# A fused attention, routing and expert kernel: order of the third token group at the end of attention, and how the first two slots' rows are loaded

## The diff under test

At the end of the last pair, ScalarE does `soft(2)` ahead of the last turned copy and the copy-out of tile T-2. VectorE does `logits` of group 2 ahead of its last turned copy, and `place(2)` between `normalise` of T-2 and `normalise` of T-1. TensorE does `ranks(2)` between the two last turnings. The quads of the first two slots are issued on two queues: quads 0 and 2 by ScalarE, 1 and 3 by SyncE, each after its own wait for the scatters. The row numbers of these two slots are read into registers once `rows_ready` is set, ahead of that wait. SyncE's loads stand ahead of its raw weight chunks of expert 1. For all other slots the order is as before.

```diff
@@ -404,6 +404,12 @@
     x2_bank = [ps_o[:, :], ps_t[:, 0:512], ps_t[:, 512:1024]]
     ps_b = [ps_s[0][:, 0:512], ps_s[0][:, 512:1024], ps_s[1][:, 0:512]]
 
+    def quad_load(eng, par, row, g):
+
+        quad = slice(g * (P // Q), (g + 1) * (P // Q))
+        eng.dma_start(xg[quad, par, :].rearrange("i (a m) -> i a m", a=Q),
+                      x_slots[bass.ds(row, P), g * P:g * P + P].rearrange("(a i) m -> i a m", a=Q)).then_inc(xg_loaded[par], 16)
+
     with nc.Block() as block:
 
         @block.sync
@@ -484,6 +490,14 @@
                 for n in range(CHUNKS):
                     sp.wait_ge(split_done, e * CHUNKS + n - RING + 1)
                     load_raw(n % 2, chunk(n))
+
+            sp.wait_ge(rows_ready, 1)
+            first_rows = [sp.value_load(slot_row[0:1, i:i + 1], min_val=0, max_val=E * REGION - P) for i in range(2)]
+            sp.wait_ge(gaps_zeroed, 16)
+            sp.wait_ge(scattered, 16 * 2 * NT)
+            for i in range(2):
+                for g in range(1, Q, 2):
+                    quad_load(sp, i, first_rows[i], g)
 
             with sp.Fori(1, E) as e:
                 stream(e, lambda n: expert_chunk(e, n))
@@ -797,9 +811,9 @@
                             m, _, u = back(n, par, t - 2)
                             o_out(m, u, False)
                 if last:
+                    soft(2)
                     turned_out(n, par, T - 1, 1, ps_s[1])
                     o_out(n, T - 2, last)
-                    soft(2)
                     o_out(n, T - 1, last)
                     soft(3)
 
@@ -811,15 +825,15 @@
             act.wait_ge(diff_ready, 1)
             act.activation(wts[:, 1, :], diff[:], ACT.Exp).then_inc(act_route, 1)
 
-            def load_xg(i, par):
-
-                row = act.value_load(slot_row[0:1, bass.ds(i, 1)], min_val=0, max_val=E * REGION - P)
+            def slot_rows(i):
+                return act.value_load(slot_row[0:1, bass.ds(i, 1)], min_val=0, max_val=E * REGION - P)
+
+            def load_xg(i, par, row, quads=range(Q)):
+
                 if has(i, 2):
                     act.wait_ge(x_turned, i - 1)
-                for g in range(Q):
-                    quad = slice(g * (P // Q), (g + 1) * (P // Q))
-                    act.dma_start(xg[quad, par, :].rearrange("i (a m) -> i a m", a=Q),
-                                  x_slots[bass.ds(row, P), g * P:g * P + P].rearrange("(a i) m -> i a m", a=Q)).then_inc(xg_loaded[par], 16)
+                for g in quads:
+                    quad_load(act, par, row, g)
 
             def xT_hi_out(i, par):
                 act.wait_ge(x_turned, i + 1)
@@ -840,15 +854,16 @@
                 act.dma_start(y_slots[bass.ds(i * P, P), :], y_sb[:, par, :]).then_inc(y_stored[par], 16)
 
             act.wait_ge(rows_ready, 1)
+            first_rows = [slot_rows(i) for i in range(2)]
             act.wait_ge(gaps_zeroed, 16)
             act.wait_ge(scattered, 16 * 2 * NT)
-            load_xg(0, 0)
-            load_xg(1, 1)
+            for i in range(2):
+                load_xg(i, i, first_rows[i], range(0, Q, 2))
             xT_hi_out(0, 0)
-            load_xg(2, 0)
+            load_xg(2, 0, slot_rows(2))
             xT_hi_out(1, 1)
             relu(0)
-            load_xg(3, 1)
+            load_xg(3, 1, slot_rows(3))
 
             def act_slot(i, half, par, y, nxt):
                 hT_hi_out(i - 1)
@@ -856,7 +871,7 @@
                     xT_hi_out(i + 1, 1 - par)
                 relu(i)
                 if not isinstance(i, int) or i + 3 < SLOTS:
-                    load_xg(i + 3, 1 - par)
+                    load_xg(i + 3, 1 - par, slot_rows(i + 3))
                 if y:
                     store_y(i - 2, par)
 
@@ -1068,8 +1083,8 @@
                     pv(n, half, par, T - 2, False, last)
                     pv(n, half, par, T - 1, False, last)
                     turn_o(n, T - 2, last)
+                    ranks(2)
                     turn_o(n, T - 1, last)
-                    ranks(2)
                     ranks(3)
 
             pe.wait_ge(consts, 5)
@@ -1397,16 +1412,16 @@
                 if last:
                     turned_out(n, T - 2, 1)
                     normalise(n, T - 3, last)
+                    logits(*GROUPS[2])
                     turned_out(n, T - 1, 0)
-                    logits(*GROUPS[2])
                     add_noise(2)
                     best(2)
                     which(2)
                     choose(2)
                     normalise(n, T - 2, last)
+                    place(2)
                     normalise(n, T - 1, last)
                     logits(*GROUPS[3])
-                    place(2)
                     add_noise(3)
                     best(3)
                     which(3)
```

## The program it belongs to

```python
# q, k, v: [2, 8, 768, 64]; bucketed attention, then a top-2 expert layer over 1,536 tokens, then a rational layer
q_bucket = sum(((q @ proj) > 0) * 2 ** arange(6)); k_bucket = the same of k
scores = where(q_bucket == k_bucket, q @ k.T / 8, -1e9)
attn = softmax(scores) @ v
x = attn.transpose(0, 2, 1, 3).reshape(1536, 512)

noisy = x @ w_gate + log1p(exp(x @ w_noise)) * noise        # [1536, 8]
top2, top2_w = the two best experts of each token, softmax of their two values
for e in range(8):                                          # w1[e]: 512 x 1024, w2[e]: 1024 x 512
    out[tokens of e] += weight * (relu(x[tokens of e] @ w1[e]) @ w2[e])

h = out @ w_in                                              # 512 x 2048
g = (a0 + a1*h + a2*h**2 + a3*h**3) / (1 + |b0*h| + |b1|*h**2 + 1e-6)
return g @ w_out                                            # 2048 x 512
```

## Where the time went without the edit

| | before |
| --- | --- |
| time, median of 3 runs | 986.96 us (984.72 to 989.23) |
| the profiled execution's own time | 987.53 us |
| its span | 985.7 us |
| PE busy | 915.6 us (93%) |
| DVE busy | 584.6 us (59%) |
| ACT busy | 495.8 us (50%) |
| POOL busy | 451.2 us (46%) |

### One profiled run, no edit

One profiled execution on the slowest core, in us unless ns is written; L12 is line 12 of the kernel. 1 busy time (PEld: TensorE's weight loads), 2 busy tenths in 40 slices (PEclk: granted clock), 3 DMA queues, 4 the chain that ended last, 5 costly groups with the idle time before them and its releaser, 6 DMA issues.

```text
span 985.7 us, 17793 instructions
## 1 busy us (share of the span) xinstructions
PE 915.6 (93%) x5505; PEld 789.2 (80%) x5506; DVE 584.6 (59%) x1232; ACT 495.8 (50%) x886; POOL 451.2 (46%) x361
## 2 busy tenths in 40 slices
PE   6899999999963999999999999997599999999998
PEld 5788888888852888888888888885489999999997
DVE  7689888899774222322222222221499877877775
ACT  3677787777640222222222222220377777777775
POOL 5633353335444536545644446500767554453222
PEclk9999999999985999999999999999699999999999
DMA  9963454253326768967868587813621100110000
GB/s 203 265 208 91 121 133 124 82 126 88 138 103 203 243 211 265 289 211 236 277 212 253 184 276 239 264 61 118 215 63 65 50 28 22 53 43 0 33 1 32
DMA packets 88148, 143.63 MB, mean 146 GB/s; under 512 B 15522, under 2 KB 47778, under 8 KB 87586
## 3 DMA queue, kind: packets, MB, share of 16 engines
q1 hardware_dynamic: 46450, 72.19, 24.8%
q0 software_dynamic: 19328, 54.53, 17.2%
q10 hardware_dynamic: 22320, 16.26, 5.6%
HBM read 123.30 MB, written 19.66 MB: 145 GB/s over the span
## 4 chain that ended last, share of the span: by engine, by line
PE 69%; DVE 12%; issue 5%; DMA 5%; POOL 3%; SPq 2%; ACT 2%; ACTq 0%; another core or an unknown queue 0%; DVEq 0%; POOLq 0%
PE ps_s L1107 18%; PE ps_o L1132 17%; PE ps_s L1175 13%; PE ps_t L1161 6%; DVE mx L1266 4%; PE ps_m L1161 3%; PE ps_s L1161 3%; PE ps_s L1118 3%; DMA q_in<-in_q 2%; PE ps_t L989 2%; PE ps_o L1002 1%; DVE tile_t L1243 1%; DVE qm L1256 1%; DMA k_in<-in_k 1%; SPq L433 1%
## 5 line engine op out<-in xcount | busy, mean ns | idle before, releaser
L555 POOL TENSOR_TENSOR w_r<-raw,w_r 128x1024 f32 (+1 forms) x72 | 171.4, 2398 | 109.9 <-DMA raw<-in_moe_w 47.9
L1107 PE MATMUL ps_s<-w_r,xT 128*128 x744 | 179.9, 398 | 17.0 <-DVE xT L1480 17.0
L1132 PE MATMUL ps_o<-w_r,hT 128*128 x744 | 175.6, 392 | 2.6 <-DVE hT L1484 2.6
L1107 PEld LDWEIGHTS ps_s<-w_r,xT 128*128 128x128 f32 x744 | 139.4, 191 | 45.3 <-issue 17.2
L1132 PEld LDWEIGHTS ps_o<-w_r,hT 128*128 128x128 f32 x744 | 140.7, 189 | 32.2 <-issue 2.8
L1175 PE MATMUL ps_s<-w_r,g_r 128*128 128x512 f32 x576 | 145.3, 397 | 4.4 <-DVE g_r L1566 4.4
L1490 DVE COPY y_sb<-ps_o 128x512 f32<-128x512 f32 x31 | 21.4, 691 | 211.6 <-PE ps_o L1132 211.6
L1175 PEld LDWEIGHTS ps_s<-w_r,g_r 128*128 128x128 f32 x576 | 107.5, 190 | 25.0 <-issue 4.3
L690 POOL TENSOR_TENSOR m<-q,g_r 128x384 f32<-128x384 f32 x64 | 66.0, 1031 | 113.9 <-DVE g_r L1554 113.7
L832 ACT ACTIVATE hT<-ps_s 128x1024 fp32r<-128x1024 f32 x31 | 31.8, 1026 | 160.2 <-DVE y_sb L1490 121.7
L749 ACT ACTIVATE prob<-ps_s,nb,sc 128x768 f32<-128x768 f32 x96 | 95.1, 991 | 20.2 <-DVE nb L1271 19.6
(11 more groups left out here) (240 smaller groups left out, 1480.5 us busy)
## 6 DMA issues: line engine op xcount, KB each, us to landing
w_r<-in_moe_w POOLq DMA_DIRECT2D x32, 1024.0 KB, 8.0
raw<-in_moe_w SPq DMA_DIRECT2D x56, 512.0 KB, 3.7
q_in<-in_q SPq DMA_DIRECT2D x56, 176.0 KB, 3.5
k_in<-in_k SPq DMA_DIRECT2D x56, 176.0 KB, 4.5
xg<-x_slots ACTq DMA_DIRECT2D x124, 64.0 KB, 3.4
y_slots<-y_sb ACTq DMA_DIRECT2D x31, 256.0 KB, 4.2
raw<-in_moe_w SPq DMA_DIRECT2D x16, 256.0 KB, 2.9
raw<-in_moe_w_in SPq DMA_DIRECT2D x8, 512.0 KB, 5.4
```

Of the source, the lines that this page charges most:

```text
L555: pool.tensor_tensor(of_chunk(buf, 1, n), raw[:, par, :], of_chunk(buf, 0, n).bitcast(F), ALU.subtract).then_inc(split_done, 1)
L1107: mm = pe.matmul(ps_s[0][:, o * 512:o * 512 + 512], xT[:, par, part, c * P:c * P + P], w_r[:, buf, wpart, col:col + 512], start=(c == 0 an ...
L1132: mm = pe.matmul(ps_o[:, :], hT[:, part, c * P:c * P + P], w_r[:, buf, wpart, col:col + DM], start=(c == 0 and part == 0 and wpart == 0), ...
```

## Timing with the edit

New time over old: 0.995, so faster.

| | before | after |
| --- | --- | --- |
| time, median | 987.83 us (984.34 to 990.74, 22 runs) | 982.16 us (979.58 to 986.5, 22 runs) |
| ratio to before, 95% interval | | 0.995 [0.9939, 0.9961] |
| the profiled execution's own time | 987.53 us | 980.57 us |
| its span | 985.7 us | 978.7 us |
| PE busy | 915.6 us (93%) | 912.2 us (93%) |

The kernel is faster by 0.5%, with an interval of 0.39 to 0.61%, which is 3.9 to 6.0 us. The spans of the two traces differ by 7.0 us, and part of that will turn out to be chance.

The account below looks back on a forecast made before the run. The prediction took a chain through GpSimd's eight serial scatters to bound TensorE's start. Terms of 2.9 and 2.1 us made 5.0, with 4.6 taken as likeliest: 982.4 us, range 980.2 to 984.8.

Parts of the forecast that it names:

- The bound: Between attention and experts: serial scatters set TensorE's start at 311.30 us; what is gained ahead should reach the end whole.
- First term: Group 2's first scatter after attention: with soft(2) earlier, scatters start near 289.7 us, 2.9 us sooner.
- Second term: First slots' row loads: rounding starts 3.35 us after the scatters' landing instead of 5.44, 2.1 us sooner.
- The pause of 2.56 us: Ahead of ScalarE's copy: if for code, it may move, shrinking the first term to about 1.2 us, sum 3.3.
- The sum: Both terms ahead of TensorE's start: together 5.0 us, 3.3 if the pause moves; 4.6 us taken as likeliest.

Follow-up runs that it names:

- extra products: Kernel after plus products of constants on TensorE: 13 in the gap before the first slot, 980.49 us; with T-2 turned early too, 981.33; in all waits, 978.88.

## Looking back

### Why the prediction was right

The forecast was 982.4 us, within 980.2 to 984.8; the time was 982.16 us. The main cause of the 0.5% is the new order of token group 2, which let GpSimd's eight last scatters start some 2.8 us sooner. With the order alone the kernel took 983.49 us against 986.84 us for the kernel before beside it, a ratio of 0.9962 [0.9949, 0.9975]. The rest is the loads: TensorE started 0.9 to 1.3 us sooner behind the scatters' landing, and with one queue for all loads the early row numbers alone gave 0.9 us of it. In the time this part is not clear of noise: the loads and the early numbers without the new order gave 0.9996 [0.9979, 1.0013].

- **The bound.** I said that a chain through the scatters sets TensorE's start, and that the start carries to the end. Right: from the second slot's relu (ScalarE's first step behind a slot's up-products) to the last slot's relu all 14 traces show the same 341.89 us, and ten copies on VectorE, a delay of 5.66 us put ahead of the start, made the kernel slower than the kernel before (ratio 1.0021 [1.0006, 1.0037]).
- **First term, the order: forecast 2.9 us.** Right in mechanism and size. ScalarE's logarithm for group 2 was to move ahead of its copy-out of tile T-2, so that only the turning, `normalise` and `place` stay behind that copy; from the copy to the first scatter it was 5.18 us before and 2.34 us after. Group 2's first scatter moved from 11.1 us after attention's last exponential to 8.1 to 8.3 us, and the last landing from 22.75 and 22.82 us after it to 20.10 and 19.91 us, in two traces each, so 2.65 to 2.9 us. In two of the other kernels' traces the last part of a scatter landed 2.0 to 2.5 us late; a second trace of one of them did not show it again. GpSimd's eight scatters at 1.26 us each stayed full: group 3's places were ready at 292.94 us, and its first scatter went out at 293.76 us, when the last of group 2 was through.
- **Second term, the loads: forecast 2.1 us. This is the step that failed.** TensorE started 7.06 us behind the landing before and 6.17 and 5.79 us in two traces after, so 0.9 to 1.3 us; in five further kernels with the same loads and no delay it was 5.77 to 6.58 us, so 0.5 to 1.3 us by all of them. I had summed 1.05 us for two issues on each queue, 1.5 us to the landing and 0.73 us for the turning (3.28 us; the forecast wrote 3.35) and so expected ScalarE's rounding 3.35 us behind the scatters' landing. It came after 4.55 and 4.17 us. The step that was too short is the landing: from the start of slot 0's last issue it took 2.96 and 2.58 us with two queues, and 1.94 us with all loads on one queue. Two things run beside slot 0's last rows there: slot 1's rows, and two raw weight chunks of 512 KB, which the change put behind SyncE's row loads, so that they go out 2.85 us behind the scatters' landing instead of 54 us ahead of it. With both held back until slot 0's rows had landed, the turning started 3.18 us behind the scatters instead of 3.79 and 3.41. Which of the two costs this is open. With all quads on one queue and the early numbers kept, TensorE started after 6.12 us and the ratio was 0.9959 [0.9943, 0.9974] against 0.995 [0.9939, 0.9961]. So the second queue earned nothing that shows, and the early numbers earned what the term gave. The Trainium skill says as much (DMA: Bandwidth & Descriptors, Issuing engines are not separate DMA queues): transfers started by several engines interleave on the same 16 DMA engines, and only the time to start them is saved. The traces agree as far as slot 0's last rows go: 3.77 us behind the scatters with two queues and 3.71 with one.
- **The pause of 2.56 us ahead of ScalarE's copy.** I weighed that it might be a pause for code that could move ahead of the last turned copy, and took 0.4 us off for it. It did not move: the copy came 5.9 to 6.0 us after the last exponential in all 14 traces, with the logarithm ahead of it or behind it, and also when TensorE's products of tile T-1 were put behind the turning of T-2. ScalarE waits there for TensorE's count of the products of T-2, which came 2.0 us after their recorded end, while the count of T-1's came at the recorded end. Why the count is late, and whether TensorE itself pauses, is open.
- **The sum.** The chain's own gain is 2.65 to 2.9 plus 0.9 to 1.3, or 3.5 to 4.2 us, where I had 5.0, marked down to 4.6 for a pause that did not move. The timed gain is 3.9 to 6.0 us by its interval. The two overlap only at their edges, and what may be above 4.2 us is open. A delay of 5.66 us ahead of TensorE's start cost 7.2 us with an uncertainty of 2.4, which allows one to one and allows more. The forecast is nearer to the measured time than to the chain's gain, so part of its closeness is luck.

The span fell by 7.0 us in the two first traces, more than the change explains. Of that, 1.1 us lies ahead of the changed stretch, 2.65 is the order, 0.9 the loads, 1.15 the first slot's up-products and 1.6 the last slot; everything else took back 0.4. The stretch ahead of the change varies by more than that between kernels that do the same up to there: attention's last exponential starts between 279.16 and 283.40 us in the 14 traces. The last two terms are chance: in a second trace of the kernel after the first slot took 8.66 us, longer than before, and the last slot 16.27 us, as before.

### What to carry to other kernels

Look for what one engine waits for in a hand-over, and ask whether another group's work, ready already, can run inside that wait; here that moved a queue of eight serial scatters by 2.8 us with no work saved. Before spreading small transfers over queues, look at when the last one lands, not at how fast they are issued, and at what else the new place in a queue pushes back (here two weight chunks of 512 KB). When two traces differ by more than the chain explains, take a second trace of the same kernel before explaining the rest.

### What the runs showed of the hardware that I had not expected

The granted clock of TensorE makes two lengths differ between runs of one kernel. After an idle time of 13.7 to 21.6 us in the eleven traces without extra products the first slot starts at 0.5 (1.2 GHz) and rises to 1.0 (2.4 GHz) at moments that differ: 5.8 us after its start in the kernel before, 3.4 us in one trace of the kernel after. The windows of before (span; busy time and count of each engine; granted clock, DMA share, GB/s) show the rise in their second line:

```profile
316.00:317.00 1.00, 1.00 (x3) 0.73 (x3) 0.00 (x0) 0.00 (x0) 0.00 (x0) 0.50 1.09 393
317.00:318.00 1.00, 1.00 (x6) 0.82 (x5) 0.00 (x0) 0.00 (x0) 0.26 (x1) 0.94 1.10 410
```

and so do those of the kernel after:

```profile
309.00:310.00 1.00, 1.00 (x4) 0.81 (x3) 0.00 (x0) 0.00 (x0) 0.00 (x0) 0.50 1.10 377
310.00:311.00 1.00, 1.00 (x6) 0.83 (x5) 0.00 (x0) 0.00 (x0) 0.00 (x0) 0.97 1.15 386
```

The first slot took 7.1 to 8.7 us in these eleven traces, and 5.76 us in the three with them. The last slot has 2.58 us of idle time in every trace without them there. Behind it the clock stood at 0.5 for a while in some and at 1.0 throughout in others: 16.0 to 16.3 us or 14.6 to 14.7. Together that is 3.2 us between the shortest and the longest pair of lengths, half of the 6.4 us between the lowest and the highest run of the kernel before. Two other stretches vary as well, for no cause that the traces show: the time to attention's last exponential by 4.2 us (279.16 to 283.40 us), and the last stage up to its first output copy by 2.4 us (90.3 to 92.7 us). The Trainium skill says that the number of slow products at a start varies between runs of the same kernel (TensorE: Matmul & The Clock Gate, What's actually happening); the two traces of the kernel after agree, with 7.34 and 8.66 us for the first slot.

The second thing is that a recorded end of products can be 2 us before the engine that waits for them is let go: with tile T-2 turned early, 24 products of 128x128 were recorded as 1.53 us from 284.82 us, and ScalarE's copy behind them started at 288.34 us. The next 24, recorded as 2.67 us from 289.20 us, let their copy go at 291.92 us, 0.05 us after the recorded end; the granted clock was 0.70 and 0.50 there. So a recorded end can be right or 2 us early, and the start of the waiting engine tells which.
